# Top-32 attention and two feed-forward blocks: the top-32 search split into larger and smaller halves

### Which function is being tuned?

```python
scores = scale * np.matmul(q, k.transpose(0, 1, 3, 2))
kth = np.partition(scores, -top_k, axis=-1)[..., -top_k:-top_k + 1]      # top_k = 32
scores = np.where(scores >= kth, scores, -1000000000.0)
scores = scores - np.max(scores, axis=-1, keepdims=True)
attn = np.exp(scores)
attn = attn / (np.sum(attn, axis=-1, keepdims=True) + 1e-09)
x = np.matmul(attn, v)                     # then laid out as 2304 x 512
h = x @ w1_in;  x = (h - np.tanh(h)) @ w1_out
h = x @ w2_in;  g = np.where(h > 0, h, np.exp(np.minimum(h, 0)) - 1);  out = g @ w2_out
```

### What does the change do?

ScalarE's copy of the scores stays, but VectorE now also reads one half of the scores (columns 288 to 575) straight from PSUM and the other (columns 0 to 287) from SBUF, and writes their elementwise maximum to columns 0 to 287 of `work` and their minimum to columns 288 to 575. The first two rounds (MAX8 and MATCH_REPLACE8) go over the 288 larger elements alone, the last two over all 576. The 16 largest of the larger elements are among the 32 largest of all, so the 32nd largest is the smaller of the 16th and the 32nd value found; GpSimd takes that minimum in one more small operation before the biases. TensorE's next scores now wait for both folds. The sum plus epsilon and its reciprocal move from GpSimd to VectorE.

```diff
--- before.py
+++ after.py
@@ -203,7 +203,7 @@
         g_at = at[0]
         gt_hi, gt_lo, gt_raw = place_split("gT", [P, 2, N])
         gt_tanh = place("tanh_h", [P, 2, N], offset=g_at)
-        best = place("best", [P, 3, 1 + TOP])
+        best = place("best", [P, 3, 2 + TOP])
         small = place("bias_and_sums", [P, 11])
         bias = [small[:, 0:2], small[:, 2:4]]
         sums = [small[:, 4:5], small[:, 5:6]]
@@ -254,7 +254,7 @@
         blank_set, ident_set, floor_set, zeros_set, power_set = (
             sem("blank_set"), sem("ident_set"), sem("floor_set"), sem("zeros_set"), sem("power_set"))
         w_high, w_split = sem("w_high"), sem("w_split")
-        scored, copied = sem("scored"), sem("copied")
+        scored, copied, folded, bounded = sem("scored"), sem("copied"), sem("folded"), sem("bounded")
         chain, chain_late = sem("chain"), sem("chain_late")
         biased, cut, exped, summed, inverted, normed = (
             sem("biased"), sem("cut"), sem("exped"), sem("summed"), sem("inverted"), sem("normed"))
@@ -487,6 +487,7 @@
                     pe.wait_ge(k_split, k_split_of[u.batch, 2 * u.pair + 1 if u.tail else u.head] + 1)
                     products = ((q_hi, keys_hi), (q_hi, keys_lo), (q_lo, keys_hi))
                 after(pe, copied, u.t)
+                after(pe, folded, 2 * u.t)
                 parts = ((0, 2 * u.pair), (1, 2 * u.pair + 1)) if u.tail else ((place_, u.head),)
                 terms = [(e, h, l, r) for e, h in parts for l, r in products]
                 for i, (e, h, l, r) in enumerate(terms):
@@ -804,30 +805,52 @@
                 hi, lo, raw = w2_out_piece(c)
                 nc.vector.tensor_tensor(lo, raw, hi, ALU.subtract).then_inc(w2o_split, 1)

+            def fold(u, op, half):
+
+                if half == 0:
+                    after(ve, chain_late, (u.t - 1) * 3)
+                    ve.wait_ge(copied, u.t + 1)
+                nc.vector.scalar_tensor_tensor(out=wk[:, u.t % 2, half * HALF:(half + 1) * HALF], in0=ps[:, 1, 0:HALF],
+                                               scalar=SCALE, in1=sc[:, u.t % SCORES, 0:HALF], op0=ALU.mult, op1=op
+                                               ).then_inc(folded, 1)
+
+            def row(u, n):
+                return wk[:, u.t % 2, 0:HALF] if n < 2 else wk[:, u.t % 2, :]
+
             def top(u, n):

-                src = sc[:, u.t % SCORES, :] if n == 0 else wk[:, u.t % 2, :]
                 done = chain if n < 2 else chain_late
                 if n == 0:
-                    ve.wait_ge(copied, u.t + 1)
+                    ve.wait_ge(folded, u.t * 2 + 1)
                     after(ve, biased, u.t - 2)
                 elif n == 1:
                     ve.wait_ge(chain, u.t * 4 + 2)
                 elif n == 2:
                     ve.wait_ge(chain, u.t * 4 + 4)
+                    ve.wait_ge(folded, u.t * 2 + 2)
                 else:
                     ve.wait_ge(chain_late, u.t * 3 + 2)
-                nc.vector.max(best[:, u.t % 3, 1 + n * EIGHT:1 + (n + 1) * EIGHT], src).then_inc(done, 1)
+                nc.vector.max(best[:, u.t % 3, 1 + n * EIGHT:1 + (n + 1) * EIGHT], row(u, n)).then_inc(done, 1)

             def drop(u, n):

-                src = sc[:, u.t % SCORES, :] if n == 0 else wk[:, u.t % 2, :]
                 if n < 2:
                     ve.wait_ge(chain, u.t * 4 + 2 * n + 1)
                 else:
                     ve.wait_ge(chain_late, u.t * 3 + 1)
-                nc.vector.match_replace(wk[:, u.t % 2, :], best[:, u.t % 3, 1 + n * EIGHT:1 + (n + 1) * EIGHT], src,
+                nc.vector.match_replace(row(u, n), best[:, u.t % 3, 1 + n * EIGHT:1 + (n + 1) * EIGHT], row(u, n),
                                         LOWEST).then_inc(chain if n < 2 else chain_late, 1)
+
+            def sum_eps(u):
+                i = u.t % 2
+                ve.wait_ge(exped, u.t + 1)
+                nc.vector.tensor_scalar(sums_eps[i], sums[i], EPS, None, ALU.add).then_inc(summed, 1)
+
+            def invert(u):
+                i = u.t % 2
+                ve.wait_ge(summed, u.t + 1)
+                after(ve, normed, u.t - 1)
+                nc.vector.reciprocal(rinv[i], sums_eps[i]).then_inc(inverted, 1)

             def difference(i):

@@ -844,7 +867,10 @@
             nc.vector.memset(best[:, :, 0:1], 0.0).then_inc(floor_set, 1)
             nc.vector.memset(vals[0:P - REST, FULL, :, :], 0.0).then_inc(zeros_set, 1)
             for s in range(-1, LAST + 1):
-                new, old = unit(s), unit(s - 1)
+                new, old, exped_u = unit(s), unit(s - 1), unit(s - 2)
+                if new:
+                    fold(new, ALU.max, 0)
+                    fold(new, ALU.min, 1)
                 if new:
                     top(new, 0)
                 if old:
@@ -857,8 +883,12 @@
                     top(new, 1)
                 if old:
                     top(old, 3)
+                if exped_u:
+                    sum_eps(exped_u)
                 if new:
                     drop(new, 1)
+                if exped_u:
+                    invert(exped_u)
                 if h_in.get(s - 1, -1) >= EARLY:
                     g_low_part(h_in[s - 1])
                 if h_in.get(s, -1) >= EARLY:
@@ -930,19 +960,12 @@
             def biases(u):

                 po.wait_ge(chain_late, u.t * 3 + 3)
+                nc.gpsimd.tensor_scalar(best[:, u.t % 3, TOP + 1:TOP + 2], best[:, u.t % 3, TOP:TOP + 1],
+                                        best[:, u.t % 3, TOP // 2:TOP // 2 + 1], LOWEST, ALU.min, ALU.max).then_inc(bounded, 1)
+                po.wait_ge(bounded, u.t + 1)
                 after(po, exped, u.t - 1)
-                nc.gpsimd.tensor_tensor(bias[u.t % 2], best[:, u.t % 3, 0:TOP + 1:TOP],
-                                        best[:, u.t % 3, TOP:0:1 - TOP], ALU.subtract).then_inc(biased, 1)
-
-            def sum_eps(u):
-                i = u.t % 2
-                po.wait_ge(exped, u.t + 1)
-                after(po, normed, u.t - 1)
-                nc.gpsimd.tensor_scalar(sums_eps[i], sums[i], EPS, None, ALU.add).then_inc(summed, 1)
-
-            def invert(u):
-                po.wait_ge(summed, u.t + 1)
-                nc.gpsimd.tensor_tensor(rinv[u.t % 2], sums_eps[u.t % 2], minus_one, ALU.pow).then_inc(inverted, 1)
+                nc.gpsimd.tensor_tensor(bias[u.t % 2], best[:, u.t % 3, 0:TOP + 2:TOP + 1],
+                                        best[:, u.t % 3, TOP + 1:0:-TOP], ALU.subtract).then_inc(biased, 1)

             def norm(u):
                 po.wait_ge(inverted, u.t + 1)
@@ -982,9 +1005,6 @@
                     q_low_part(q_split_slot[s - 1])
                 for n in k_split_slot.get(s - 1, ()):
                     k_low_part(n)
-                if exped_u:
-                    sum_eps(exped_u)
-                    invert(exped_u)
                 if old:
                     biases(old)
                 if s in q_blank_slot:
```

### Where does the old version spend its time?

The page is one execution under the profiler, slowest core; times in us unless marked ns, Lnnn a source line. Parts: engine busy times, 40 slices in busy tenths (PEclk is TensorE's granted clock), DMA queues, the critical chain, the costliest instruction groups (busy, mean ns, idle before and its releaser), DMA issues.

```text
span 1187.3 us, 23778 instructions
## 1 busy us (share of the span) xinstructions
PE 1134.3 (96%) x8552; PEld 995.0 (84%) x8552; DVE 846.0 (71%) x1679; ACT 727.7 (61%) x1741; POOL 662.9 (56%) x1085
## 2 busy tenths in 40 slices
PE   4668999999999999999999999999999999999997
PEld 2456999999999999999999999988888888888886
DVE  7999999999999999999999991545422223223121
ACT  4888888888888888888888884444322222222221
POOL 3899778877779777779777773012222222222221
PEclk9766999999999999999999999999999999999999
DMA  5340012001021010121100102530020020010000
GB/s 172 101 135 19 14 46 81 17 16 34 22 75 47 15 33 8 32 66 51 33 15 15 33 1 72 196 125 1 1 72 1 1 72 1 0 54 1 1 36 18
DMA packets 53028, 51.34 MB, mean 43 GB/s; under 512 B 9136, under 2 KB 40368, under 8 KB 52912
## 3 DMA queue, kind: packets, MB, share of 16 engines
q1 hardware_dynamic: 52912, 49.83, 14.1%
HBM read 40.37 MB, written 9.44 MB: 42 GB/s over the span
## 4 chain that ended last, share of the span: by engine, by line
PE 90%; POOL 5%; DVE 2%; issue 1%; ACT 0%; DMA 0%; SPq 0%; POOLq 0%
PE ps L542 19%; PE ps L560 17%; PE ps L577 17%; PE ps L598 17%; PE ps L521 7%; PE ps L495 7%; PE ps L506 5%; POOL w_in_lo L905 2%; POOL w_out_lo L905 1%; PE ps L507 1%; DVE best L820 1%; DVE work L829 1%; POOL bias_and_sums L945 1%; POOL scores L950 1%; POOL qT_twice_lo L919 0%
## 5 line engine op out<-in xcount | busy, mean ns | idle before, releaser
L820 DVE MAX8 best<-work 128x8 f32<-128x576 f32 x432 | 310.7, 747 | 0.1
L1000 POOL TENSOR_TENSOR elu_lo<-elu_h,elu_hi 128x512 fp32r<-128x512 f32 x72 | 92.8, 1289 | 357.9 <-ACT elu_hi L632 357.9
L829 DVE MATCH_REPLACE8 work<-best,work 128x576 f32<-128x576 f32 x288 | 214.1, 743 | 0.0
L885 DVE TENSOR_SCALAR exp_h<-exp_h 128x512 f32<-128x512 f32 x72 | 30.8, 428 | 239.9 <-ACT exp_h L773 239.9
L542 PE MATMUL ps<-xT_hi,w_in_hi 128*128 128x256 f32 x576 | 176.9, 307 | 1.8 <-POOL xT_lo L911 1.8
L560 PE MATMUL ps<-gT_hi,w_out_hi 128*128 128x256 f32 x576 | 172.8, 300 | 0.4 <-DVE gT_lo L841 0.4
L773 ACT ACTIVATE exp_h<-ps 128x512 f32<-128x512 f32 x72 | 43.1, 598 | 199.0 <-PE ps L577 199.0
L542 PE MATMUL ps<-xT_lo,w_in_hi 128*128 128x256 f32 x576 | 163.5, 284 | 0.0
L542 PE MATMUL ps<-xT_hi,w_in_lo 128*128 128x256 f32 x576 | 163.3, 283 | 0.0
L560 PE MATMUL ps<-gT_hi,w_out_lo 128*128 128x256 f32 x576 | 162.2, 282 | 0.0
L560 PE MATMUL ps<-gT_lo,w_out_hi 128*128 128x256 f32 x576 | 161.9, 281 | 0.0
(11 more groups left out here) (75 smaller groups left out, 2934.4 us busy)
## 6 DMA issues: line engine op xcount, KB each, us to landing
qT_twice_raw<-qT SPq DMA_DIRECT2D x128, 64.0 KB, 2.2
w_in_raw<-w_in SPq DMA_DIRECT2D x8, 1024.0 KB, 5.4
w_out_raw<-w_out SPq DMA_DIRECT2D x8, 1024.0 KB, 5.4
kT_halves_raw<-kT SPq DMA_DIRECT2D x64, 72.0 KB, 2.3
ffn_yT<-yT_of_tiles SPq DMA_DIRECT2D x18, 256.0 KB, 2.7
v_rows<-v SPq DMA_DIRECT2D x16, 256.0 KB, 2.9
yT_raw<-ffn_yT SPq DMA_DIRECT2D x4, 1024.0 KB, 5.4
out<-out_rows SPq DMA_DIRECT2D x16, 256.0 KB, 2.5
```

The source lines that it names most:

```text
L820: nc.vector.max(best[:, u.t % 3, 1 + n * EIGHT:1 + (n + 1) * EIGHT], src).then_inc(done, 1)
L829: nc.vector.match_replace(wk[:, u.t % 2, :], best[:, u.t % 3, 1 + n * EIGHT:1 + (n + 1) * EIGHT], src, LOWEST).then_inc(chain if n < 2 els ...
L1000: nc.gpsimd.tensor_tensor(g2_lo[:, f % 2, :], g2[:, f % 2, :], g2_hi[:, f % 2, :], ALU.subtract).then_inc(g2_split, 1)
```

### How long did it take before?

| what | before |
|---|---|
| time, median of 3 (lowest to highest) | 1187.31 us (1187.24 to 1188.25) |
| profiled execution: time, which is its span | 1187.3 us |
| TensorE / VectorE / ScalarE / GpSimd busy share | 96% / 71% / 61% / 56% |
| busy of 60 to 80 us: PE, DVE, ACT, POOL | 12.70, 19.56, 17.00, 19.31 us, granted clock 0.67 |
| busy of 120 to 140 us | 20.00, 19.83, 16.20, 14.74 us, granted clock 1.00 |
| busy of 600 to 700 us | 100.00, 100.00, 82.92, 76.68 us, granted clock 1.00 |
| GpSimd sum plus epsilon L941, power L945, biases L934 | 219, 560, 195 ns each |

### Did it help?

Change in run time: -0.41%.

The kernel after takes 1183.00 us (median of 4, 1182.26 to 1183.97) against 1187.78 us for the kernel before on the same chip. The ratio is 0.9959, with a 95% interval of 0.9946 to 0.9971, so it is faster by 0.4%.

What follows compares the result with a forecast made beforehand. TensorE bounds from 104.75 us on, VectorE then GpSimd before. Twenty slots at 0.19 us (3.8) plus 1.5 us of lag: 1187.3 - 5.3 = 1182.0 us, range 1175.5 to 1187.0, chance of faster 0.80.

Steps and rivals of the forecast that it cites:

- TensorE from 104.75 us on: From the first h step to the end: TensorE alone sets the time, slots 9.63 us per two, which a shorter search cannot shorten.
- a VectorE limit: Rival in the follow-up forecasts: VectorE's search sets the pace in all of attention, giving 1207 or 1053 us; no chance given.
- VectorE's slot, predicted 4.63 us: Slots ahead of the first h step: VectorE needs 4.63 us a slot after the change, 0.19 less than 4.82.
- The fold: VectorE's search: each 288-wide fold from PSUM costs about 0.43 us, two 0.86, judged by a 512-wide operation at 0.69.
- The two small sums: Sum plus epsilon and reciprocal, moved to VectorE: about 0.15 us together in each slot.
- GpSimd, predicted relief of 0.5 us a slot: Slots with weight pieces: GpSimd falls net about 0.5 us, from 5.01 to 4.5, and no longer sets the pace.
- The sum: Ahead of the first h step: 3.8 us from twenty slots plus about 1.5 us of lag, 5.3 us off 1187.3.
- lag of GpSimd behind VectorE: Ahead of the first h step: GpSimd runs about 1.5 us behind VectorE, and the change removes that too.
- TensorE's wait for the folds: TensorE's next scores: the new wait stays hidden, as scores, copy and folds take about 2.5 us of a 4.2 us slot.
- The way to the other side: Attention slots: folds and small operations cost 0.3 us more, VectorE waits for exp, slot 4.9 us, 1197 us; chance of slower 0.10.

### Why was the prediction right?

**The main cause: the first h step starts 4.66 us earlier, at 100.09 instead of 104.75 us, because GpSimd has less to do in the slots ahead of it.** The first h step is the first work of the feed-forward block on TensorE, and from there on TensorE is full. The traced spans differ by 5.3 us. Of these, 3.65 us lie in the 13 slots in which GpSimd makes the low parts of the weights (61.50 against 65.15 us). Another 0.85 us lie ahead of the first of these weight pieces (33.85 against 34.70 us) and 0.16 us between the last and the first h step. The other 0.7 us lie between the first h step and the last tanh in the chain of waits (645.9 and 645.2 us), which is less than kernels with the same slots differed by there (642.7 to 645.3 us).

In the 13 slots GpSimd sets the pace, before and after. Before, it never waited in them. After, it waited only 1.06 us, for ScalarE at 81 and at 90 us. Its small operations of a slot took 0.63 us up to the scaling of the row, where they had taken 1.00. Thirteen slots at 0.37 are 4.8 us, less the 1.06 of waits 3.75, against 3.65 measured. The opposite case fits as well: with the folds, but with the sum and the reciprocal left on GpSimd, the small operations took 1.60 us, and the slots grew by 0.60 us each, from 5.01 to 5.61. And with VectorE 0.9 us a slot shorter still, the slots stayed at 4.73 us.

**TensorE from 104.75 us on: right.** The prediction said that a shorter search cannot shorten what comes after the first h step. From that step to the last tanh in the chain the kernel took 645.9 us before and 645.2 after, and from there to the end 436.7 in both. With 0.2 us more on VectorE in each of 120 late slots the time stayed (1181.3 us), and with 0.9 us less in every slot too (1183.7 us), where a VectorE limit would have given 1207 and 1053 us.

**VectorE's slot, predicted 4.63 us: 4.47 measured.** The fold was put at 0.43 us of engine time by a 512-wide operation, and takes 0.37, since the next operation starts before the recorded 0.45 us are over (two in 0.82 us, the next 0.74 after the first began). The two small sums, put at 0.15 together, took 0.12: the slot was 4.35 us with the folds alone, and moving the sums alone took it from 4.82 to 4.94. The miss did no harm, because VectorE does not set the pace where the weight pieces are made. Ahead of them it counts only in part: with 0.9 us a slot less on VectorE the first weight piece came at 33.59 instead of 33.85 us, since GpSimd waited for ScalarE there.

**GpSimd, predicted relief of 0.5 us a slot: 0.37 measured.** The prediction took GpSimd to 4.5 us and said that it "no longer sets the pace". Without its waits it needed 4.65 us, more than VectorE's 4.47, so this step was wrong. The limit behind it is close: with the weight pieces spread over more slots, about 0.5 us a slot less for GpSimd, it began to wait (7.0 us in all), but VectorE's slots were 4.64 us long and the traced first h step came only 0.9 us earlier, at 99.23 us. Attend, TensorE's multiplication by v, takes 2.40 us at the lower clock there and 1.24 at full clock, and TensorE, ScalarE and VectorE wait for each other in turn; the runs did not settle which of them sets these 4.64 us.

**The sum was right in part by luck.** The prediction took 20 slots at 0.19 us on VectorE, 3.8 us, and 1.5 us of lag of GpSimd behind VectorE, together 5.3 us. VectorE's slot in fact became 0.35 us shorter, which would give 7 us by the same sum, and GpSimd held the slots for 13 of the 20. No row shows the 1.5 us of lag; 13 slots at 5.01 against 4.82 us would give 2.5. The first h step was forecast at 99.5 us and came at 100.09; the time was forecast at 1182.0 us and measured at 1183.0.

**The two parts need each other.** With the sums alone on VectorE and the search whole, the kernel took 1193.8 us: VectorE's slot of 4.94 us passed TensorE's mean of 4.9. With the folds and the sums left on GpSimd it took 1201.1 us: the added minimum lifted GpSimd's early slots from 5.01 to 5.61 us and the first h step went to 112.05 us. The prediction added the gains of both; in fact each half by itself is a loss.

**TensorE's wait for the folds: hidden, as predicted.** In the kernel after TensorE waited 14.8 us for them up to 100 us. While GpSimd makes the weight pieces without waiting for anyone (33.85 to 81 us), this wait cannot have lengthened the slots, and from 140 to 600 us TensorE was busy for 459.87 of 460 us. The two runs aimed at this wait do not isolate it: with both folds from SBUF VectorE and GpSimd delayed each other (1188.8 us), and with attend moved TensorE waited 24.3 us and the time stayed at 1183.4 us, but the early slots changed too.

**The way to the other side did not come.** The prediction feared that VectorE's slot would become 4.9 us and pass TensorE's. That is what the sums alone did: 4.94 us a slot, and 649.8 instead of 645.9 us from the first h step to the last tanh in the chain. Two more tiny operations on VectorE beside the whole change gave 4.73 us a slot, still under TensorE's 4.9, and cost 4.8 us ahead of the first h step (104.89 us; 1187.0 us in all).

### What carries over to other kernels?

When the limiting engine is full from some point on, the only worth of relieving the others is how much earlier that point comes; read it from the start of its first dense stretch. Ahead of that point, look for the engine that never waits, and count what a chain of small operations takes from its first start to the next large operation, not the sum of the records: here the records gave a relief of 0.5 us a slot and the timeline 0.37. When two engines are near their limit in the same slots, work that is moved off one is paid by the other: here each half of the change lost 6 to 14 us where the whole gained 5. Moving deadlines may be cheaper than moving work: spreading the weight pieces over slots up to their use seems to add to the gain (ratio 0.9937, against 0.9959 for the change alone, with intervals that overlap a little, so not settled) with the operations and engines unchanged.

### What did the runs show of the hardware that was not expected?

VectorE and GpSimd delayed each other when VectorE's fold read both operands from SBUF: two folds took 2.42 us beside a GpSimd weight piece and 0.80 alone, and GpSimd's q piece rose from 729 to 1072 ns, its one-column minimum from 261 to 441 ns. With one operand from PSUM the fold took 451 ns on average, and GpSimd's q piece took what it had taken before the change (730 ns). The kernel took 1188.8 us with the one and 1183.0 with the other. The fold from SBUF was another instruction as well (tensor_tensor, not scalar_tensor_tensor), which no run separates. The Trainium skill, GPSIMD Engine Reference, section 8 (Key points), says that GpSimd shares its SBUF interfaces with VectorE and that they contend with VectorE instructions that have two SBUF inputs; by that rule, the traces agree.

Kernels with the same slots differed by up to 2.5 us between the first h step and the last tanh in the chain, and this went with when the granted clock rose. The rows are stretches of the windows view (length; busy us of PE, PEld, DVE, ACT, POOL with counts; granted clock, DMA share, GB/s), first of the kernel after and then of the one with the extra operation in the late slots, which starts only at slot 24:

```profile
100.00:105.00 5.00, 4.10 (x21) 3.71 (x21) 5.00 (x17) 3.63 (x9) 4.82 (x7) 0.50 0.10 26
105.00:110.00 5.00, 5.00 (x39) 4.39 (x40) 3.05 (x10) 3.70 (x9) 4.44 (x7) 0.63 0.00 0
```

```profile
100.00:105.00 5.00, 4.09 (x35) 3.84 (x35) 5.00 (x17) 4.24 (x11) 4.82 (x7) 0.78 0.10 26
105.00:110.00 5.00, 5.00 (x50) 4.53 (x45) 4.73 (x15) 4.20 (x13) 4.73 (x8) 1.00 0.00 0
```

The first needed 645.2 us to that tanh, the second 642.7. Differences of this size between two of the kernels here are not to be read as an effect of the edit.
